# A fused attention and two feed-forward layers on one core: the first layer's block loop written out, and one normalisation moved by one piece

## What was changed

On TensorE, VectorE and ScalarE the eight blocks of the first layer are written out with the block number as a constant; the conditions on the loop's register become conditions at build time. GpSimd's loop over the units of blocks 2 to 7 is written out too. Two semaphores that TensorE raised once per unit, and that nobody waited for, are gone. In block 0 GpSimd normalises the first unit after one weight piece and not after two; the other three units keep their place. The second layer's loop and the loop on the loading queue stay.

```diff
--- before.py
+++ after.py
@@ -281,25 +279,17 @@
 
         block = ctx.enter_context(nc.Block())
 
-        HALVES = NB // 2
-
-        def first_layer(eng, token_block):
-
-
-            with eng.Fori(0, HALVES - 1) as i:
-                for half in range(2):
-                    token_block(i, half)
-            for half in range(2):
-                token_block(HALVES - 1, half)
+        def first_layer(token_block):
+            for j in range(NB):
+                token_block(j, j % 2)
 
         def second_layer(eng, token_block):
             with eng.Fori(0, NB2 // 2) as i:
                 for half in range(2):
                     token_block(i, half)
 
-        def has_attention(i, half):
-
-            return not (isinstance(i, int) and 2 * i + half == NB - 1)
+        def has_attention(j):
+            return j < NB - 1
 
 
         @block.sync
...
@@ -500,12 +490,13 @@
                 split_rest(j)
             for k in range(PAIRS):
                 first, end = act_pieces(k), act_pieces(k + 1)
-                for j in range(first, min(first + 2, end)):
+                ahead = min(first + (2 if k else 1), end)
+                for j in range(first, ahead):
                     split_rest(j)
                 normalise(PAIRS + k, k, 1)
-                for j in range(first + 2, end):
+                for j in range(ahead, end):
                     split_rest(j)
-            with pool.Fori(2, NB) as a:
+            for a in range(2, NB):
                 for k in range(PAIRS):
                     normalise(PAIRS * a + k, k, 1)
 
...
@@ -629,36 +620,31 @@
                 act.wait_ge(x_in, 16 * j + 16)
                 nc.scalar.copy(x2_hi[half][:, k, :], x_raw[:, k, :]).then_inc(x_hi_ready, 1)
 
-            def first_block(i, half):
-                j = 2 * i + half
+            def first_block(j, half):
                 for p in range(PLACES):
                     c = p // 3
-                    s = 2 * C1 * i + C1 * half + c
+                    s = C1 * j + c
                     if p % 3 == 1:
                         act.wait_ge(gate_ready, s + 1)
                         act.wait_ge(hidden_ready, s + 1)
                         nc.scalar.activation(gated[:, 0:TB], gate_ps, ACT.Tanh, scale=0.5).then_inc(tanh_ready, 1)
                     if p % 3 == 0 and c:
                         high_part(s - 1, (c - 1) % 2, TB)
-                    if p == 3 and (half or isinstance(i, int)):
+                    if p == 3 and j:
                         copy_out(j - 1, s - 1, y_ps)
-                    elif p == 3:
-                        with act.If(i > 0):
-                            copy_out(j - 1, s - 1, y_ps)
-                    if has_attention(i, half):
+                    if has_attention(j):
                         attention(j + 1, 1 - half, p)
                         k, at = divmod(p, SLOT)
                         piece = act_pieces(k) + at
-                        if not half and not isinstance(i, int) and piece < P1:
-                            with act.If(i < 1):
-                                first_weights_hi(piece)
+                        if not j and piece < P1:
+                            first_weights_hi(piece)
                     else:
                         if p >= 6:
                             weights_hi(p - 6)
                         if 6 <= c < 6 + KC and p % 3 == 2:
                             split_loaded_x_hi(0, 0, c - 6)
                 high_part(s, (C1 - 1) % 2, TB)
-                if not has_attention(i, half):
+                if not has_attention(j):
                     for piece in range(3 * C1 - 6, P2):
                         weights_hi(piece)
 
...
@@ -711,7 +697,7 @@
 
             def average_v(a, k):
                 q = PAIRS * a + k
-                mode = 0 if isinstance(a, int) and a == 0 else 1
+                mode = 1 if a else 0
                 if mode:
                     dve.wait_ge(vsrc_in[0], 16 * (q - PAIRS) + 32)
                     dve.wait_ge(att_ready, q)
...
@@ -879,14 +864,11 @@
                                                        op0=ALU.mult, op1=ALU.mult).then_inc(hidden_ready, 1)
                     if p % 3 == 0 and c:
                         low_part(s - 1, (c - 1) % 2, TB)
-                    if p == 3 and (half or isinstance(i, int)):
+                    if p == 3 and j:
                         copy_out(j - 1, s - 1, y_ps)
-                    elif p == 3:
-                        with dve.If(i > 0):
-                            copy_out(j - 1, s - 1, y_ps)
-                    if has_attention(i, half):
-                        attention(j + 1, 1 - half, p, not isinstance(i, int))
-                    elif not has_attention(i, half) and 6 <= c < 6 + KC and p % 3 == 2:
+                    if has_attention(j):
+                        attention(j + 1, 1 - half, p, j < NB - 2)
+                    elif 6 <= c < 6 + KC and p % 3 == 2:
                         split_loaded_x_lo(0, 0, c - 6)
                 low_part(s, (C1 - 1) % 2, TB)
 
...
@@ -960,7 +942,6 @@
                                          start=True, stop=True, skip_group_check=True)
                 if mode:
                     pe.wait_ge(qk_averaged, q + 1)
-                    pe.sem_inc(scores_begun, 1)
                     down_scores(k, mode)
                     local_scores(k, half, mode).then_inc(scores_ready, 1)
                 else:
...
@@ -1101,11 +1079,8 @@
                         pe.wait_ge(hidden_ready, s + 1)
                         pe.wait_ge(w_ready, 3 * c + 2)
                         products(val_ps, 3 * c + 1, (x_hi[half], x_lo[half])).then_inc(pre_ready, 1)
-                    if p % 3 == 2 and (c or half or isinstance(i, int)):
+                    if p % 3 == 2 and s:
                         outputs((c - 1) % C1, j if c else j - 1, s - 1)
-                    elif p % 3 == 2:
-                        with pe.If(i > 0):
-                            outputs(C1 - 1, j - 1, s - 1)
 
             def second_block(i, half):
                 j = 2 * i + half
```

More of the change, by code:

```diff
@@ L242, in build @@
         turned_zeroed = sem("turned_zeroed")
-        scores_begun = sem("scores_begun")
         scores_ready = sem("scores_ready")
@@ L260, in build @@
         down_copied = sem("down_copied")
-        outputs_begun = sem("outputs_begun")
         att_ready = sem("att_ready")
@@ L682, in second_block @@
                         split_loaded_x_hi(j + 1, 1, c - 6)
-            first_layer(act, first_block)
+            first_layer(first_block)
             second_layer(act, second_block)
@@ L863, in low_part @@
                 nc.vector.tensor_tensor(h_lo[r][:, 0:width], hidden[r][:, 0:width], h_hi[r][:, 0:width].bitcast(F32), ALU.subtract).then_inc(h_lo_ready, 1)
-            def first_block(i, half):
-                j = 2 * i + half
+            def first_block(j, half):
                 for p in range(PLACES):
                     c = p // 3
-                    r, s = c % 2, 2 * C1 * i + C1 * half + c
+                    r, s = c % 2, C1 * j + c
                     if p % 3 == 1:
@@ L914, in second_block @@
                         split_loaded_x_lo(j + 1, 1, c - 6)
-            first_layer(dve, first_block)
+            first_layer(first_block)
             dve.wait_ge(alpha_in, 16)
@@ L986, in pair_outputs @@
                 pe.wait_ge(down_copied, q + 1)
-                if mode:
-                    pe.sem_inc(outputs_begun, 1)
                 for t in range(TILES):
@@ L1124, in second_block @@
                             outputs(C1 - 1, NB - 1, STEPS1 - 1)
-            first_layer(pe, first_block)
+            first_layer(first_block)
             pe.wait_ge(gated_ready, STEPS1 + 1)
```

## The program it belongs to

```python
# q, k, v: (4, 8, 576, 64); factor = 4; scale = 1 / sqrt(64)
q_d, k_d, v_d = means of 4 neighbouring rows of q, k, v
out_up = np.repeat(softmax(scale * q_d @ k_d.T) @ v_d, 4, axis=2)
mask = np.abs(pos[:, None] - pos[None, :]) < 4
out_local = softmax(np.where(mask, scale * q @ k.T, -1e9)) @ v
x = (out_up + out_local) as (2304, 512)
g = x @ w_gate                          # (512, 1536)
x = (g / (1 + np.exp(-g)) * (x @ w_val)) @ w_out
h = x @ w_in                            # (512, 2048)
out = (np.maximum(h, 0) + alpha * np.minimum(h, 0)) @ w_out2
```

## The kernel as it stood

| | us |
|---|---|
| median of 3 timed runs | 970.51 |
| lowest and highest timed run | 970.36, 974.99 |
| the profiled execution's own time | 971.96 |
| its span in the trace | 970.2 |
| TensorE (PE) busy, matmuls | 945.4 (97%) |
| VectorE (DVE) busy | 514.1 (53%) |
| ScalarE (ACT) busy | 292.5 (30%) |
| GpSimd (POOL) busy | 139.0 (14%) |
| instructions' own transfers (queues 8 and 14) | 1.22 MB, 0.5% of the 16 DMA engines |

### Its profile

The page is one execution under the profiler, slowest core; times in us unless marked ns, Lnnn a source line. Parts: engine busy times, 40 slices in busy tenths (PEclk is TensorE's granted clock), DMA queues, the critical chain, the costliest instruction groups (busy, mean ns, idle before and its releaser), DMA issues.

```text
span 970.2 us, 21725 instructions
## 1 busy us (share of the span) xinstructions
PE 945.4 (97%) x8552; PEld 886.6 (91%) x8552; DVE 514.1 (53%) x1072; ACT 292.5 (30%) x759; POOL 139.0 (14%) x158
## 2 busy tenths in 40 slices
PE   5899999999999999999999999999999999999998
PEld 3799998999998999999999999999999999999997
DVE  7476655655655565555644544444444444454443
ACT  5565332333333333333334531111111111111111
POOL 6676010000000000010105830000000000000000
PEclk9999999999999999999999999999999999999999
DMA  8564211211220312212106520010010100100000
GB/s 261 154 205 144 91 54 49 85 54 46 96 67 26 101 59 77 68 52 87 39 15 196 167 87 1 1 66 1 1 65 0 65 0 0 65 0 0 32 0 32
DMA packets 31750, 63.23 MB, mean 65 GB/s; under 512 B 2992, under 2 KB 14256, under 8 KB 31664
## 3 DMA queue, kind: packets, MB, share of 16 engines
q1 hardware_dynamic: 31664, 62.02, 20.4%
HBM read 52.57 MB, written 9.44 MB: 64 GB/s over the span
## 4 chain that ended last, share of the span: by engine, by line
PE 91%; DMA 3%; POOL 2%; DVE 1%; issue 1%; ACT 1%; SPq 1%; ACTq 0%; DVEq 0%
PE ps L1044 50%; PE ps L1081 20%; PE ps L1064 14%; POOL w_lo L452 2%; DMA w_raw<-w 2%; PE ps L994 1%; PE ps L935 1%; PE ps L1006 1%; DMA vsrc_early<-vsrc 1%; PE ps L945 1%; PE ps L976 1%; DVE h_lo L863 0%; DVE x_lo L786 0%; ACT w_hi L563 0%; POOL local_one L471 0%
## 5 line engine op out<-in xcount | busy, mean ns | idle before, releaser
L1044 PE MATMUL ps<-x_hi,w_hi 128*128 128x288 f32 x768 | 233.2, 304 | 6.2 <-issue 3.6
L1044 PE MATMUL ps<-x_lo,w_hi 128*128 128x288 f32 x768 | 227.6, 296 | 0.0
L1044 PE MATMUL ps<-x_hi,w_lo 128*128 128x288 f32 x768 | 226.8, 295 | 0.0
L614 ACT CAST h_hi<-hidden 128x288 fp32r<-128x288 f32 (+1 forms) x192 | 90.8, 473 | 383.7 <-DVE hidden L900 331.9
L863 DVE TENSOR_TENSOR h_lo<-hidden,h_hi 128x288 fp32r<-128x288 f32 (+1 forms) x192 | 113.1, 589 | 95.6 <-ACT h_hi L614 92.4
L1044 PEld LDWEIGHTS ps<-x_hi,w_hi 128*128 128x128 f32 x768 | 144.8, 189 | 10.7 <-issue 4.0
L1044 PEld LDWEIGHTS ps<-x_hi,w_lo 128*128 128x128 f32 x768 | 145.4, 189 | 0.0
L1044 PEld LDWEIGHTS ps<-x_lo,w_hi 128*128 128x128 f32 x768 | 145.2, 189 | 0.0
L898 DVE TENSOR_SCALAR gated<-ps,alpha_sb 128x384 f32<-128x384 f32 x96 | 59.3, 618 | 159.3 <-PE ps L1044 159.3
L1064 PE MATMUL ps<-h_hi,w_hi 128*128 128x288 f32 x384 | 115.4, 300 | 0.0
L1081 PE MATMUL ps<-w_lo,h_hi 128*128 128x512 f32 x288 | 113.2, 393 | 0.0
(11 more groups left out here) (128 smaller groups left out, 1436.4 us busy)
## 6 DMA issues: line engine op xcount, KB each, us to landing
w_raw<-w SPq DMA_DIRECT2D x68, 256.0 KB, 2.7
qk<-qk SPq DMA_DIRECT2D x30, 436.0 KB, 3.7
vsrc_one<-vsrc SPq DMA_DIRECT2D x29, 288.0 KB
vwin<-vwin SPq DMA_DIRECT2D x30, 192.0 KB, 2.4
y_t<-y_sb SPq DMA_DIRECT2D x8, 576.0 KB, 3.4
x_raw<-y_t SPq DMA_DIRECT2D x6, 768.0 KB, 5.6
out<-y_sb SPq DMA_DIRECT2D x5, 768.0 KB, 4.0
qk_early<-qk SPq DMA_DIRECT2D x2, 436.0 KB, 6.2
```

Of the source, the lines that this page charges most:

```text
L614: nc.scalar.copy(h_hi[r][:, 0:width], hidden[r][:, 0:width]).then_inc(h_hi_ready, 1)
L1044: mm = nc.tensor.matmul(out_ps, w[:, piece, 128 * k:128 * k + 128], x_parts[low][:, k, :], start=(k == 0 and n == 0), stop=(k == KC - 1 an ...
```

## Timing with the edit

The edit hardly moved the run time (-0.25%).

| | us |
|---|---|
| before, median of 17 runs beside those of the changed kernel | 971.68 |
| changed, median of 17 runs | 969.0 (966.98 to 972.04) |
| ratio changed to before | 0.9975, 95% interval 0.9966 to 0.9985 |
| forecast | 965.9, range 963.2 to 968.8 |

The kernel is faster, by 0.25%, which is about half of what was forecast; the median lies 0.2 us above the range. The forecast started from the median of three runs of the kernel before, 970.51 us; the median of 17 is 971.68, so its starting point was 1.2 us low. In the profiled execution the span fell from 970.2 to 968.7 us.

A forecast was written before the change was run, and what follows sets the result against it. TensorE, busy 97% of the span, was taken to bound the kernel where the change acts. Gaps, clock, late piece and increments with branches and arithmetic: 970.5 - 3.8 - 0.8 + 0.5 - 0.5 = 965.9 us, range 963.2 to 968.8.

The forecast's parts named there:

- the late weight piece: Block 0, GpSimd: the piece now behind the normalisation's wait frees its stage some 5 us later; put at 0.5 us lost.
- The reordering: GpSimd in block 0: gains nothing; TensorE never waited for weights there, so 0.5 us was put down as loss.
- case for a slower kernel: Straight code outruns instruction transfers, late weight piece holds TensorE in block 0: three 2 us stalls, no gain, 976 us; slower 0.08.
- The two gaps at the loop's returns: TensorE, first layer's loop, blocks 2 and 4: 1.9 us each, 3.8 us together, should both go when written out.
- The term for the clock: TensorE behind the second gap: low granted clock for 4 us loses 1.7 us; half counted as saved, 0.8 us.
- All of this lies on the path: TensorE's two loop-return gaps: the 3.8 us they cost was claimed to count fully in the kernel's time.
- Increments and register arithmetic: Removed semaphore increments, 56 on TensorE, with branches and register arithmetic: perhaps 0.5 us gained, an estimate.

## Afterwards

### Why the forecast was half right: the loop's price was about right, the late weight piece cost not 0.5 us but 2 to 3

**Main cause.** The changed kernel took 0.9975 of the time before because writing the blocks out brought about 4.5 us, and the other part of the change took more than 2 of them back: GpSimd normalises the first unit of block 0 after one weight piece and no longer after two. With everything written out and GpSimd's old order the kernel took 966.7 us against 971.24 (ratio 0.9951); with GpSimd's new order alone, all loops kept, it took 974.44 us (ratio 1.0029, 2.8 us). The forecast had put the new order at 0.5 us. Its starting point, a median of three runs, was 1.2 us below the median of 17; from 971.68 the same sum gives 967.1 us, and the saving was still put 1.9 us too high.

**The reordering, put at 0.5 us: the step that failed.** The forecast said that the late piece's staging buffer comes free some 5 us later, and it did: the low part of piece 7 started at 40.90 us, where it had been done by 36.5. Then it argued that TensorE never waited for weights, so the delay would cost little. TensorE didn't wait for weights after the change either. ScalarE did. It writes the high part of piece 10, which is loaded into the buffer that piece 7 left, and in its fixed order this comes directly ahead of the four copies of the first unit's transposed tile, here called the turning. Its wait for that transfer grew from under 1 us to 4.58 us, the turning slipped from 41.29 to 45.48 us, and TensorE, which had waited at most 0.3 us for that tile before, waited 2.81 us. With ScalarE's piece 10 moved behind the turning 0.2 us of that wait were left, and the kernel took 968.13 us (ratio 0.9961). That lies between the changed kernel and the old order, and the intervals don't tell whether this place is all of the loss or half of it; that stays open. The forecast did name the late piece as one of three stalls of 2 us in its case for a slower kernel, to which it gave a chance of 0.08.

**The two gaps at the loop's returns: right within what was measured, the clock beside them not shown.** The forecast took 1.9 us for each of two gaps on TensorE, and 0.8 us for a low clock that followed one of them, 4.6 us in all. Measured were 4.5 us, with an interval from about 3.2 to 6.2 us. In the profiled executions blocks 1 and 3 of the first layer went from 68.9 to 66.9 us, 2.0 us each. The term for the clock is not confirmed. By the mean granted clock of 57 timed runs of the kernel before, 24 had no such drop (clock 1.0, mean 971.1 us) and 20 had a clock of 0.998, as the profiled execution with its one stretch of 3.4 us has (mean 972.4 us). But without the loops 3 of 6 runs were also under 1.0, so no run shows that the change removes the low clock. Among runs at clock 1.0 alone, on one chip, the loops' removal brought 4.6 us (971.0 us in 12 runs, 966.4 in 3). So the nearness of 4.6 and 4.5 us is in part luck.

**"All of this lies on the path": right for the whole change, wrong for TensorE alone.** With TensorE alone written out nothing was gained (971.92 us, ratio 1.0005). ScalarE's own return of the loop held its tanh until 4.1 us into the block, and TensorE waited 1.8 us, 11 us into the block, for a tile that hangs on it. With TensorE and ScalarE written out the whole gain was there (ratio 0.9949), with VectorE and GpSimd still looping. The forecast named TensorE's rows alone and was saved by the change's having written out ScalarE too; that was luck.

**The clock made the loss larger.** In the changed kernel the granted clock was 0.64, 0.50, 0.50 and 0.65 in the four windows of 2 us from 46 us on, at and behind the wait of 2.81 us. Between 46.6 and 53.4 us it was at the lower of its two levels (1.2 against 2.4 GHz). TensorE worked from 47.5 us on; 5.9 us at half clock cost about 3 us, an estimate, and block 0 was 3.4 us longer than in the profiled execution of the kernel before. Of 17 timed runs of the changed kernel 14 had a mean clock under 1.0: those at 1.0 took 967.9 us in the mean, those at 0.998 took 968.9 and those at 0.996 took 970.6. With GpSimd's new order alone all 12 were under 1.0, and 6 of them at 0.996, which 4 of the 57 runs of the kernel before had. The Trainium skill, in "TensorE: Matmul & The Clock Gate", Part 1, says that the clock falls to half when TensorE has been idle; the stretches at and behind the waits of this case agree, though not every wait had one. The clock is hardly all of the loss: the three runs of the changed kernel at 1.0 took 967.9 us, and three at 1.0 with the old order, everything written out, took 966.4; with so few runs the shares stay open. The forecast counted low clock as a thing that the change removes, and not as one that a new wait brings.

**Increments and register arithmetic, put at 0.5 us of gain: nothing seen.** Blocks 5 and 6 take 66.9 us both in the kernel before, where block 5 has the register arithmetic and both have the increments, and in the changed one; they differ by at most 0.1 us.

**How full the idle time is filled.** With everything written out and no piece ahead of the first normalisation the ratio was 0.9987, with one 0.9975, with two 0.9951, with three 0.9953. GpSimd is idle for 3.0 us ahead of the normalisation in the kernel before; no cost of pieces put there is seen, and pieces put behind it are late. Three pieces ahead had the lowest median (966.38 us) but isn't told apart from two.

### What to carry to other kernels

Before putting work behind a wait, ask what becomes free when it is done, which transfer waits for that, and which engine has that transfer's data next in its fixed order; the reader's own waits before the change say nothing of it. A loop's return can stall several engines at once and only the last shows in the profile, so write out all that stall: here TensorE and ScalarE. When a change brings in a new wait of TensorE, look at the granted clock behind it too. An engine's idle time in front of a wait is the place for work that frees buffers.

### What the runs showed of the hardware

A return of the loop cost TensorE's sequencer 3.6 and 3.7 us in the first layer (the branch records of the trace of before, at 165.5 and 301.5 us); about 1.8 us of each showed as idle matmul time; the last matmul before the first return started only at 167.61 us, 2.1 us after the branch. With TensorE's loop alone kept the two returns took 3.4 and 3.3 us. The returns of the second layer's loop in the same trace took 0.23 and 0.22 us. The transfers of instructions say what differs. The views of DMA queues of the kernel before, for one turn of the first layer's loop (170 to 304 us), for the first turn of the second layer's (562 to 696 us) and for the rest of that loop (700 to 960 us, where no instruction queue is listed); the columns are transfers, MB, share of 16 engines:

```profile
q1 hardware_dynamic: 4032, 8.69, 20.9%
q8 instruction: 15, 0.25, 0.8%
q14 instruction: 5, 0.04, 0.1%
```

```profile
q1 hardware_dynamic: 1985, 2.95, 6.6%
q8 instruction: 6, 0.10, 0.3%
q14 instruction: 3, 0.02, 0.1%
```

```profile
q1 hardware_dynamic: 3184, 5.51, 6.2%
```

The larger queue, q8, is TensorE's: with TensorE alone written out it moved 0.95 MB and not 1.02, while q14 stayed at 0.20; with all but TensorE written out it stayed at 1.02 MB and q14 fell to 0.16. The Trainium skill, in "Runtime: NRT & Kernel Launch", section "Instruction fetch mechanics", says that instructions are fetched ahead in blocks in straight order, and that a taken branch to code outside what is held stops the engine until a transfer has brought it. It gives 128 KiB as TensorE's store. The trace agrees with both: 0.25 MB doesn't fit and its return took 3.6 us, 0.10 MB fits and its return took 0.23 us; no run here has a loop of a size between them. Written out, the whole program moved 0.95 MB and 0.16 MB of instructions on the two queues, less than the 1.02 and 0.20 MB of the loops, and in the profiled execution of the changed kernel TensorE had no wait in blocks 1 to 6. So it is the jump back that stalls, and not the amount: the changed kernel's straight code brought in 0.21 MB on q8 in the same stretch (170 to 304 us).
